# The first tile's attention: four copies of q and k move from VectorE to ScalarE, and the first weight casts move later

## What was changed

VectorE no longer copies q and k of units 4 to 7; ScalarE does, after the exponentials of rounds 2 to 5, on a semaphore of its own. ScalarE's casts of the first weights move from rounds 3, 4, 6, 7 to rounds 5, 6, 7, 7, and GpSimd's subtractions move behind later normalizations.

```diff
+        s_qk_later_ready = sem("s_qk_later_ready")
...
             first_normalize(3)
+            first_normalize(4)
+            first_normalize(5)
             split_w_in(0)
-            first_normalize(4)
+            first_normalize(6)
             split_w_out(0)
-            first_normalize(5)
-            first_normalize(6)
+            first_normalize(7)
             split_w_in(1)
-            first_normalize(7)
             split_w_out(1)
             split_w_in(2)
...
+            def s_qk_copied(i):
+
+                return (s_qk_ready, i + 1) if i < 4 else (s_qk_later_ready, i - 3)
...
-                    pe.wait_ge(s_qk_ready, i - 1)
+                    pe.wait_ge(*s_qk_copied(i - 2))
...
-                pe.wait_ge(s_qk_ready, i + 1)
+                pe.wait_ge(*s_qk_copied(i))
...
+            def first_copy_qk(i):
+                act.wait_ge(s_transposed, i + 1)
+                act.wait_ge(s_scored, 2 * (i - 1))
+                nc.scalar.activation(s_qk[i % 2], s_bank_t[i % 2][:, 0:448], ACT.Copy).then_inc(s_qk_later_ready, 1)
...
                 first_exp(r, range(2, 4))
-                if r in (3, 6):
-                    first_split_w_in_hi(r // 3 - 1)
-                if r in (4, 7):
-                    split_w_out_hi(r // 7)
+                if 2 <= r and r + 2 < HALVES:
+                    first_copy_qk(r + 2)
+                if r == 5:
+                    first_split_w_in_hi(0)
+                if r == 6:
+                    split_w_out_hi(0)
+                if r == 7:
+                    first_split_w_in_hi(1)
+                    split_w_out_hi(1)
...
                 if r == 2:
                     first_copy_qk(3)
-                if 2 <= r and r + 2 < HALVES:
-                    first_copy_qk(r + 2)
```

## The computation

```python
for c in range(nc):                        # chunks of 32 queries, 16 keys to the left, 8 to the right
    k_full = np.concatenate([mem_k, k_ctx], axis=2)          # 8 memory keys in front
    v_full = np.concatenate([mem_v, v_ctx], axis=2)
    scores = scale * np.matmul(q_c, k_full.transpose(0, 1, 3, 2))
    scores = scores - np.max(scores, axis=-1, keepdims=True)
    a = np.exp(scores)
    a = a / (np.sum(a, axis=-1, keepdims=True) + 1e-09)
    out[:, :, c_start:c_end] = np.matmul(a, v_full)
x = attn_out as (3072, 512)
g = s * np.maximum(x @ w_in, 0.0) ** 2 + b
x = g @ w_out                              # first block, d_ff = 2048
h = x @ w_in2
return (h * (1.0 / (1.0 + np.exp(-1.702 * h)))) @ w_out2     # second block
```

## Baseline

| what | value |
| --- | --- |
| time, median of 3 | 1151.93 us (1150.47 to 1151.94) |
| the profiled execution's own time, its span | 1151.67 us, 1149.9 us |
| TensorE busy | 1135.4 us, 99% of the span |
| VectorE, ScalarE, GpSimd busy | 74%, 53%, 37% |
| 22 to 28 us: TensorE, VectorE, ScalarE, GpSimd busy | 5.70, 5.40, 4.80, 4.06 us of 6 |
| 56 to 60 us: TensorE, GpSimd busy; granted clock | 1.48, 3.84 us of 4; 0.97 |
| 60 to 64 us: TensorE, GpSimd busy; granted clock | 2.52, 3.92 us of 4; 0.50 |

### Profiler output for the unedited kernel

The page is one execution under the profiler, slowest core; times in us unless marked ns, Lnnn a source line. Parts: engine busy times, 40 slices in busy tenths (PEclk is TensorE's granted clock), DMA queues, the critical chain, the costliest instruction groups (busy, mean ns, idle before and its releaser), DMA issues.

```text
span 1149.9 us, 18186 instructions
## 1 busy us (share of the span) xinstructions
PE 1135.4 (99%) x6314; PEld 978.0 (85%) x6314; DVE 852.3 (74%) x1696; ACT 611.2 (53%) x1369; POOL 421.1 (37%) x377
## 2 busy tenths in 40 slices
PE   8899999999999999999999999999999999999998
PEld 5789999999988888888888888888888888888887
DVE  6657665666778798967889677879578887677663
ACT  5556666666645444744447444447443465444352
POOL 3788422222334462134640245521245511344300
PEclk9989999999999999999999999999999999999999
DMA  8857444465223422424224234224242233321231
GB/s 154 185 133 164 100 104 96 92 158 123 68 69 101 143 74 83 152 91 147 74 74 145 74 108 147 74 83 145 66 161 94 76 119 101 102 64 60 69 119 64
DMA packets 188658, 122.30 MB, mean 106 GB/s; under 512 B 107671, under 2 KB 160407, under 8 KB 188567
## 3 DMA queue, kind: packets, MB, share of 16 engines
q1 hardware_dynamic: 187344, 120.91, 37.4%
q10 hardware_dynamic: 1223, 0.23, 0.1%
HBM read 104.60 MB, written 16.52 MB: 105 GB/s over the span
## 4 chain that ended last, share of the span: by engine, by line
PE 94%; POOL 2%; SPq 1%; ACT 1%; issue 1%; DVE 1%; DMA 1%; ACTq 0%; DVEq 0%
PE psum L920 33%; PE psum L880 23%; PE psum L878 23%; PE psum L854 8%; PE psum L793 2%; PE psum L816 2%; PE psum L806 2%; PE psum L784 1%; PE psum L783 1%; DMA arena_raw<-in_mem_k_dram 1%; POOL weights L620 0%; POOL arena_raw L661 0%; POOL weights L612 0%; SPq L440 0%; ACT arena_raw L1030 0%
## 5 line engine op out<-in xcount | busy, mean ns | idle before, releaser
L920 PE MATMUL psum<-weights 128*128 128x512 f32 (+1 forms) x1680 | 419.4, 385 | 0.2 <-ACT ffn L1065 0.2
L920 PEld LDWEIGHTS psum<-weights 128*128 128x128 f32 x1680 | 315.1, 188 | 59.1 <-ACT ffn L1065 0.5
L1438 DVE TENSOR_TENSOR arena_raw<-psum,arena_raw 128x512 f32<-128x512 f32 (+1 forms) x200 | 135.2, 676 | 101.4 <-PE psum L920 99.0
L880 PE MATMUL psum<-g_hi,weights 128*128 128x384 f32 (+1 forms) x640 | 182.6, 363 | 0.0
L632 POOL TENSOR_TENSOR arena_raw<-arena_raw 128x256 f32<-128x256 f32 x40 | 35.0, 876 | 390.8 <-DMA arena_raw<-in_moe_w_in_dram 227.9
L880 PEld LDWEIGHTS psum<-g_hi,weights 128*128 128x128 f32 x640 | 115.9, 189 | 9.7
L854 PE MATMUL psum<-arena,weights 128*128 128x384 f32 x576 | 120.7, 346 | 1.3 <-ACT ffn L1065 1.3
L661 POOL TENSOR_TENSOR arena_raw<-arena_raw,ffn 96x512 f32<-96x512 f32 x56 | 69.4, 1240 | 143.4 <-DVE ffn L1342 143.4
L878 PE MATMUL psum<-weights,g_hi 128*128 128x512 f32 x384 | 118.2, 389 | 0.0
L625 POOL TENSOR_TENSOR weights<-arena_raw,weights 128x512 fp32r<-128x512 f32 x60 | 85.6, 1439 | 87.9 <-ACT weights L1096 87.9
L880 PE MATMUL psum<-g_lo,weights 128*128 128x384 f32 (+1 forms) x320 | 114.1, 357 | 0.0
(11 more groups left out here) (124 smaller groups left out, 1953.9 us busy)
## 6 DMA issues: line engine op xcount, KB each, us to landing
arena_raw<-in_moe_w_out_dram SPq DMA_DIRECT2D x160, 256.0 KB, 3.9
arena_raw<-in_moe_w_in_dram SPq DMA_DIRECT2D x80, 256.0 KB, 3.1
arena_raw<-in_k_dram SPq DMA_DIRECT2D x31, 240.0 KB
arena_raw<-in_v_dram SPq DMA_DIRECT2D x30, 240.0 KB
arena_raw<-x_scratch SPq DMA_DIRECT2D x3, 2048.0 KB, 8.9
arena_raw<-in_q_dram SPq DMA_DIRECT2D x31, 192.0 KB
out_dram<-result SPq DMA_DIRECT2D x5, 1024.0 KB, 5.1
result<-in_moe_w_in_dram SPq DMA_DIRECT2D x16, 256.0 KB, 3.6
```

The source lines that it names most:

```text
L880: last = nc.tensor.matmul(acc[c][:, 0:n], w[:, piece], g, start=start, stop=stop)
L920: last = nc.tensor.matmul(bank_of[bank][:, 0:width(i)], w[:, k * P:(k + 1) * P], x[:, k, :], start=(k + t == 0), stop=(k == 1 and t == 2))
L1438: return nc.vector.tensor_tensor(to[:, 0:w], bank_of[bank][:, 0:w], other[:, 0:w], ALU.add)
```

## Measured

New time over old: 1.0056, so slower.

The changed kernel takes 1157.97 us, median of 6 runs (1155.87 to 1158.89); the kernel before takes 1151.30 us in 6 runs (1150.47 to 1151.94). The ratio is 1.0056, 95% interval 1.0044 to 1.0069: slower by 6.67 us, where 1156.1 us in a range of 1153.6 to 1158.6 was forecast.

The account below looks back on a forecast made before the run. TensorE was taken as the bound over the whole span, with the units in a ring in the first 30 us. Waiting 3.6 plus clock 1.0 less gain 0.3 was put at about 4.2 us: 1156.1 us, range 1153.6 to 1158.6.

Parts of the forecast that it names:

- Freeing VectorE brings almost nothing (at most 0.3 us): First 30 us: taking 0.62 us of copying off VectorE shortens no period; gain at most 0.3 us.
- The units' ring: First 30 us: normalizations of units 5 and 6 start 2.60 us apart, filled by VectorE work without q and k copies.
- The buffer's release moves the loads by about 6.1 us: GpSimd's later subtraction ends near 27.0 us; w_in 1's load is issued then, 6.1 us later, with all loads behind it.
- w_out 1 takes 3 us to land: Load of w_out 1, issued near 30.4 us, lands near 33.4 us if it takes 3 us.
- V for unit 6 also comes about 3 us late, in parallel: Attention of unit 6: its v lands about 3 us late, alongside the delay of x, with no added term.
- the cast's link: ScalarE casts w_out 1 (0.61 us) before x of unit 6, near 34.0 us; first feed-forward product begins 3.6 us later.
- The clock costs perhaps 1 us: New TensorE idle time may lower the granted clock to 0.50, as before 60 us; perhaps 1 us more.
- Nothing behind takes it back: From 42.8 to 61 us GpSimd's chain of waits starts only after ScalarE's cast there, so the delay stays.

## Afterwards

### Why the prediction was right, and which steps missed

The main cause: the first weights share one buffer, so casting weight 0 later frees it later, and the load of w_in 1, issued at 26.22 instead of 20.93 us, holds v of the first tile's last attention job behind it in SyncE's fixed order. TensorE then waits 5.21 us for v and works at the half clock behind. Moving only the casts gave 1158.10 us and moving only the copies 1151.30, beside 1151.28 of the kernel before; with q, k and v loaded ahead of the weight, and the cast of w_out 1 put behind the x that TensorE waits for, the kernel with the late casts took 1151.52 us.

- **Freeing VectorE brings almost nothing (at most 0.3 us): right, and no gain was seen.** The units' ring is closed by normalizing, transposing, copying the probabilities and inverting. With the copies on ScalarE it still took 2.60 to 2.70 us a unit, and the kernel with only the copies moved took 1151.30 us.
- **The buffer's release moves the loads by about 6.1 us: right, 5.3 us measured.** The units ran 0.7 us earlier in the changed kernel's trace: TensorE waited 0.75 us there before, near 19 us, for a transfer of q and k, and not after; why that transfer came earlier stays open. The release came at 26.20 instead of 27.0 us. The lead itself was worth nothing: in that last kernel the first product began 0.66 us earlier than before, and at 38.75 us, where TensorE waited 1.25 us for a transfer of k, the lead was gone.
- **w_out 1 takes 3 us to land: too short.** It took 4.3 us (issued at 29.69, cast at 34.00), behind w_in 1, q, k and v and ahead of the next loads, with 177 to 304 GB/s moved in the windows between. It took 3.6 us in the kernel before, 3.2 to 3.9 us in the other traces with the late casts and the old order of loads, and 2.5 us with q, k and v loaded earlier. The release that came too early for the forecast and the landing that came too late nearly cancel, which is luck: x of unit 6 was forecast near 34.0 us and came at 34.54.
- **"V for unit 6 also comes about 3 us late, in parallel": this step failed.** v landed near 33.4 us and attending unit 6 moved by 3.89 us. It is ahead of the first feed-forward product in TensorE's order, so it was a link of the path, and the one that TensorE waited for (5.21 us). The attention of unit 6 ended near 34.3 us and the cast of w_out 1 near 34.6, two links that tie. So the forecast priced the wait at 3.6 us from the cast's link, and the 3.89 us came by another: that they agree is chance. Loading q, k and v first took 6.67 us down to 2.9 us; there the cast's link is the only wait left, and puts the first product 1.59 us later than before. No run cut the cast's link alone.
- **The clock costs perhaps 1 us: mis-sized, it is 2.65 to 2.70 us.** TensorE was idle from 28.2 to 33.4 us; the granted clock was 0.65 in the window 29 to 30 us, 0.50 (1.2 GHz) from 30 to 39 us though TensorE worked again from 33.4, 0.73 in the next microsecond, and 1.00 (2.4 GHz) from 40. From attending unit 6 to the product of the feed-forward's second step (step 1) the work took 6.45 us instead of 3.80, and 3.73 us when idle matmuls filled the wait. The Trainium skill ("TensorE: Matmul & The Clock Gate", What's actually happening) says that the throttled state is the default and that activity releases it; this trace agrees, as the clock falls in the idle stretch and comes back only after 6 us of work.
- **Nothing behind takes it back: right.** GpSimd's chain of weight work, from 42 to 62 us in the kernel before, started 6.52 us and ended 6.51 us later; GpSimd, idle for 4.67 us ahead of it, was waiting for ScalarE, which was late itself.

The sum was forecast as 3.6 us of waiting and 1.0 of clock less 0.3 of gain, which makes 4.3 and was put at about 4.2; the runs show 3.9 of waiting, 2.65 of clock and no gain, 6.5 us. The slowdown came out 2.5 us larger than forecast (6.67 us), and the largest part of that, 1.65 us, is the clock.

Some of the size stays open. With the clock held the median was 4.86 us above the kernel before, though the product of step 1 stood only 3.84 us later (37.18 against 33.34); with q, k and v first it was 2.88 us, against 1.59 at the first product. The traces tell of a part: their spans are 4.3 and 2.1 us longer than before. Of this, 0.4 us come near 110 us in the one, where TensorE waits once for VectorE, as it does in the changed kernel's trace; 0.5 us come between 67 and 71 us in the other, where the clock comes back from the half level that it has there in the kernel before too. The rest is within what the runs of one kernel differ by, up to 3.5 us.

### What to carry to other kernels

Moving a consumer of a shared buffer moves the load that waits for the buffer, and with it each load behind that wait in the same issue order; ask of every one of them what waits for it, above all of those that have nothing to do with the buffer. Take an engine's relief for a gain only if the engine closes the ring of waits: here the period stayed at 2.60 to 2.65 us with 0.62 us less on VectorE. A wait that puts TensorE to idle is priced as the wait plus the work behind it at the lower clock, read from the same trace before and after; here 2.65 us on top of 3.89. Where two links end within 0.3 us of each other, as v's and the cast's here, cutting one shows what the other is worth.

### What the runs showed of the hardware that was not expected

- The lower clock outlived the wait by a good deal: 5.2 us without work were followed by about 6 us of work at 0.50 granted. The 2.00 us wait with q, k and v loaded first left the clock at 1.00 (windows 28 to 36 us). That is no safe length, as the fall came at different places of nearly the same idle stretch: about 1 us into it in the changed kernel (granted 0.65 from 29 to 30 us, TensorE idle from 28.2) and about 4 us into it with only the casts moved (1.00 up to 32 us, 0.79 from 32 to 33, TensorE idle from 28.6). The work behind cost the same in both, 6.45 and 6.42 us.
- Idle matmuls kept the clock at 1.00 and delayed nothing when they ended by the time the data came (5.34 us of them, attending unit 6 at 33.45 us against 33.43 without). Nearly twice as many (9.63 us) cost more than the clock they kept: 1158.69 against 1156.00 us, and 1157.97 without any.
- In the trace with 9.63 us of idle matmuls, TensorE was 7.9 us late at step 1 and 5.7 us late from 70 us on. The clock was at 0.66 from 66 to 68 us, at 0.50 from 68 to 70 us and at 0.98 from 70 to 72 us there, while in the kernel before it was at 0.50 from 60 to 66 us and at 0.86 from 66 to 68 us: the half clock lasted about half as long, and 2.2 us of the delay were gone with it. Its four runs lie between 1157.35 and 1160.89 us; whether this stretch parts them no trace tells.
- One 128x512 matmul of plain f32 data stands in the trace as two instructions of 0.44 us, so it costs twice what one row of its group suggests.
- The same 256 KB load of w_out 1 landed 2.5 to 2.6 us after its issue with little ahead of it, and 3.2 to 4.3 us behind q, k, v and another weight.
- The wait for the buffer took place ahead of the issue: SyncE issued nothing for 8.3 us ahead of the load of w_in 1 (26.22 us). The Trainium skill ("DMA: Bandwidth & Descriptors", Anatomy of one DMA — SWDGE (gpsimd) path) says that a semaphore wait happens on the issuing sequencer before dispatch and never in the DMA engines; the trace agrees, as the loads of q, k and v, which did not need this buffer, were held too: with their order changed q went out at 17.79 us and v at 22.11 us, against 26.66 and 28.34 us.
